# Linear attention ahead of two mixtures of experts: another order on VectorE, and the routing logits in four column groups

## The chip, the cores and the metric
The kernel is one program on one core of a Trainium2 chip. The metric is the device time of the program in microseconds (us), median of the runs; beside it stands one profiled execution, whose trace gives every row below. The engines are TensorE (PE in the rows, its weight loads PEld), VectorE (DVE), ScalarE (ACT), GpSimd (POOL) and the DMA queues, which SP and POOL feed.

## What is computed
```python
# 8 batches, 8 heads, 576 positions, 64 dims; d_feat = 128
def phi(x):
    proj = x @ w_phi
    proj = proj - max(abs(proj), axis=-1)
    return concat([exp(proj), exp(-proj)])
q_p, k_p = phi(q), phi(k)
kv, z = k_p.T @ v, sum(k_p)
attn = (q_p @ kv) / (q_p @ z + 1e-06)
# 4608 rows of 512; 8 experts, 512 -> 1024 -> 512; twice
logits = x @ w_gate; e = argmax(logits)
out[rows of e] = gate_w * [sigmoid(x @ w_output_gate)[e]] * (relu(x @ w1[e]) @ w2[e])
```
The factor with the sigmoid is in the first mixture only.

## The kernel before
**Attention.** The 64 heads are worked in 32 pairs; a batch is four pairs, p = 0 to 3. Products that need full precision are made of a high and a low part (fp32r): `hi_part` on ScalarE copies q or k to the high part, `lo_part` on VectorE subtracts it, and `project` on TensorE runs three matmuls per block (L1122 to L1124). Index 0 is the queries, 1 the keys. `guard` on VectorE reduces the projection to its largest absolute value (L773) and subtracts that (L778); it also frees the PSUM area that both projections share, so the queries' projection waits for the keys' guard and the other way round. `k_features` and `q_features` on ScalarE are the exponentials, the queries' after `q_transpose`. `sum_kv` (L1148, L1153) makes kv and z in PSUM, `kv_copy` (VectorE, L783) takes it out, `kv_transpose`, `kvT_copy` (ScalarE, L572) and `kv_gate` (L1169) multiply it with the gate weights, and `kv_gate_copy` (VectorE, L787) puts that beside kv. `numerator` (L1181, L1185) then gives, in one PSUM tile per head, numerators, divisor and unnormalised logits; `divide` (L796 to L798) divides them into `x_new`. `numerator` of a pair waits for the divisions of the pair before it.

**Routing.** When a batch's four pairs are divided, its rows are routed while the next batch is computed. VectorE does `logits_sum` (L803), `route_choose` (argmax, L808 to L832), `route_gate`, `route_scale` and, after TensorE's `ranks` (L1195, L1197) and `rank_copy`, `route_places`, which gives the positions `pos_i` (L864). ScalarE copies `x_new` to `x_old` in two parts (`copy_batch`, L580) and does `gate_exp`. POOL then sends the rows with five indirect DMAs (L483) to where each expert's rows are gathered. `x_old` is single, so part 0 of `copy_batch` waits until the sends of the batch before have landed.

**Order.** Every engine's order is written out by hand and each waits on semaphores, in order. ScalarE in pair i: queries' high part of pair i+1, query features, keys' high part of i+2, `kvT_copy`, key features of i+1. SP loads q, k, v two pairs ahead, writes `nobody_row` to the gathered area during batches 0 and 1, and loads four weight pieces of 1 MB, one in the last pair of each of batches 2 to 5. In the last batch ScalarE also makes the high part of the first expert's weights, one piece behind each pair (L589), and POOL subtracts the low part (L494), two pieces ahead of the sends of the last batch but one and two behind them.

**Experts.** Units of 256 rows run through an expert's two products (L1274 to L1276, L1288 to L1290) on TensorE. In the first mixture each unit also routes the rows of the unit before: `next_T` (L1245) transposes them, `next_logits` (L1252) multiplies them with `wg2`, 512 by 8, in fp32, 8 products of 128 rows by 128 by 8, and `next_ranks` follows.

Of the kernel before, what the change touches and what calls it, by code (L numbers as in the profile page):

```python
# [33 lines left out]
P = 128  # L34
# [4 lines left out]
def build_program(nc, qk_in, v_in, v_last_in, consts_in, w12, out, B, H, S, D, E):  # L39
    FEAT = P  # L40
    HEADS = B * H
    TOK, DM = out.shape
    FF = w12.shape[1] // (2 * DM // P)
    KT = DM // P
# [16 lines left out]
    Q = P // NQ  # L61
# [11 lines left out]
    with ctx:  # L73
# [10 lines left out]
        wg2 = consts[:, 3 * FEAT + KT * 2 * GW:3 * FEAT + KT * 2 * GW + KT * E].rearrange("p (k e) -> p k e", e=E)  # L84
        w_phi_hi, w_phi_lo = [sb(f"w_phi_{n}", [P, 3, FEAT], F32R) for n in ("hi", "lo")]
        ident = sb("ident", [P, P])
        before = sb("before", [P, P], BF16)
# [202 lines left out]
        HP = H // 2  # L290
# [252 lines left out]
        def _(act):  # L543
# [9 lines left out]
            def k_features(i, first=False):  # L553
                act.wait_ge(s_shift[1], i + 1)
                if not first:
                    act.wait_ge(s_kv, i)
                a.activation(k_feat[:, 0, :, :], shift[1][:, :, :], ACT.Exp)
                a.activation(k_feat[:, 1, :, :], shift[1][:, :, :], ACT.Exp, scale=-1.0).then_inc(s_kfeat, 1)
# [15 lines left out]
            def copy_batch(b, part):  # L574
                tiles = (slice(0, 2), slice(2, RT))[part]
                if part == 0:
                    act.wait_ge(s_x, H * (b + 1))
                    if not (isinstance(b, int) and b == 0):
                        act.wait_ge(s_sent, 16 * RT * b)
                copy = a.activation(x_old[:, tiles, 0:DM].rearrange("p t (c d) -> p t c d", d=2 * D),  # L580
                                    x_rows[:, tiles, :, GW + 1:GW + 1 + 2 * D], ACT.Copy)
                if part == 1:
                    copy.then_inc(s_xold, 1)
# [16 lines left out]
            def gate_exp(b):  # L600
                act.wait_ge(s_sub, b + 1)
                a.activation(expd[:, :, :], shifted[:, :, :], ACT.Exp).then_inc(s_expd, 1)
                act.wait_ge(s_zsel, b + 1)
                a.activation(ezs[:, :], zsel[:, :], ACT.Exp, scale=-1.0).then_inc(s_ezs, 1)

            def pairs(b, first, last):
                for p in range(HP):
                    i = b * HP + p
                    par = p % 2
                    very_first = first and p == 0  # L610
                    more = not (last and p == HP - 1)
                    if more:
                        hi_part(0, i + 1, 1 - par, b * (HP // 2) + ((p + 1) // 2 + 1))
                    if not first and p == 0:
                        copy_batch(b - 1, 0)
                    for c in range(CH):
                        q_features(i, c, very_first)
                    if not (last and p >= HP - 2):
                        hi_part(1, i + 2, par, b * (HP // 2) + (p // 2 + 2))
                    if not first and p == 0:  # L620
                        copy_batch(b - 1, 1)
                    kvT_copy(i)
                    if not first and p == 1:
                        gate_exp(b - 1)
                    if more:
                        k_features(i + 1)
                    if last:
                        split_hi(p, -1, 1)

# [100 lines left out]
        def _(dve):  # L730
# [32 lines left out]
            def lo_part(which, i, par):  # L763

                dve.wait_ge(s_qkhi[which], i + 1)
                v_.tensor_tensor(qk_lo[:, which, :], qk[:, par, which, :], qk_hi[:, which, :],  # L766
                                 ALU.subtract).then_inc(s_qklo[which], 1)

            def guard(which, i, first=False):

                proj = ps_proj_start if first and which == 0 else ps_proj
                dve.wait_ge(s_proj[which], i + 1)
                v_.tensor_reduce(gmax[which][:, :], proj, axis=AX, op=ALU.max,  # L773
                                 apply_absolute_value=True).then_inc(s_gmax[which], 1)
                dve.wait_ge(s_gmax[which], i + 1)
                if not first:
                    dve.wait_ge((s_tr, s_kfeat)[which], i * (CH, 1)[which])
                v_.tensor_tensor(shift[which][:, :, :], proj, gmax[which][:, :].unsqueeze(2).to_broadcast([P, PL, FEAT]),  # L778
                                 ALU.subtract).then_inc(s_shift[which], 1)
# [5 lines left out]
            def kv_gate_copy(i):  # L785
                dve.wait_ge(s_kvg, i + 1)
                v_.tensor_copy(kv_sb[:, :, :, 0:GW], ps_kvg).then_inc(s_kvgsb, 1)  # L787
# [13 lines left out]
            def logits_sum(b):  # L801
                dve.wait_ge(s_x, H * (b + 1))
                v_.tensor_reduce(lg[:, :, :], x_new[:, :, :, 0:GW].rearrange("p t h e -> p t e h"), axis=AX,  # L803
                                 op=ALU.add).then_inc(s_lgsb, 1)
# [30 lines left out]
            def route_gate(b):  # L835

                fresh()
                dve.wait_ge(s_hot, b + 1)
                link(v_.tensor_tensor(work[:, :, :], onehot[:, :, :], lg[:, :, E:2 * E], ALU.mult))
                v_.tensor_reduce(zsel[:, :], work[:, :, :], axis=AX, op=ALU.add).then_inc(s_zsel, 1)  # L840
# [38 lines left out]
            def pairs(b, first, last):  # L879
                for p in range(HP):  # L880
                    i = b * HP + p
                    more = not (last and p == HP - 1)
                    if more:
                        guard(1, i + 1)
                        lo_part(0, i + 1, 1 - p % 2)
                    if not first:
                        if p == 0:
                            logits_sum(b - 1)
                        elif p == 1:
                            route_gate(b - 1)  # L890
                        elif p == 2:
                            route_scale(b - 1)
                    kv_copy(i)
                    if not (last and p >= HP - 2):
                        lo_part(1, i + 2, p % 2)
                    kv_gate_copy(i)
                    if more:
                        guard(0, i + 1)
                    if not first and p == 1:
                        rank_copy(b - 1)  # L900
                    divide(i, b, p, 0)
                    divide(i, b, p, 1)
                    if not first:
                        if p == 0:
                            route_choose(b - 1)
                        elif p == 2:
                            route_places(b - 1)
                            if last:
                                rows_here(0)

            dve.wait_ge(s_wphi_hi, 1)
            v_.tensor_tensor(w_phi_lo[:, :, :], w_sb[:, :, :], w_phi_hi[:, :, :], ALU.subtract).then_inc(s_wphi_lo, 1)
# [11 lines left out]
            with dve.Fori(1, B - 1) as b:  # L924
                pairs(b, False, False)
            pairs(B - 1, False, True)
            logits_sum(B - 1)
            route_choose(B - 1)
            route_gate(B - 1)
# [176 lines left out]
        def _(pe):  # L1106
# [93 lines left out]
            def pairs(b, first, last):  # L1200
                for p in range(HP):
                    i = b * HP + p
                    par = p % 2
                    loads = b * (HP // 2) + (p // 2 + 1)
                    more = not (last and p == HP - 1)
                    very_first = first and p == 0
                    if more:
                        project(1, i + 1)
                    q_transpose(i, 0)
                    q_transpose(i, 1)  # L1210
                    sum_kv(i, par, loads, 0, very_first, b if not first and p == 2 else None)
                    sum_kv(i, par, loads, 1, very_first, None)
                    q_transpose(i, 2)
                    if more:
                        project(0, i + 1, range(0, 2))
                    kv_transpose(i)
                    if more:
                        project(0, i + 1, range(2, 4))
                    kv_gate(i, p)
                    if more:  # L1220
                        project(0, i + 1, range(4, RT))
                    if not first and p == 1:
                        ranks(b - 1)
                    numerator(i, 0, very_first)
                    numerator(i, 1, very_first)
# [13 lines left out]
            for l in range(2):  # L1239
# [8 lines left out]
                def next_logits(u):  # L1248
                    pe.wait_ge(s_yTsb, u * 2)
                    for t in range(2):  # L1250
                        for k in range(KT):
                            last = t_.matmul(ps_L[:, t, :], yT[:, t, k, :], wg2[:, k, :], start=(k == 0), stop=(k == KT - 1))  # L1252
                    last.then_inc(s_L, 1)

                def next_ranks(u):
# [171 lines left out]
```

## Time and profile before
| | |
|---|---|
| median of 3 runs | 1434.76 us (1433.84 to 1435.88) |
| the profiled execution | 1434.53 us, span 1432.8 us |
| TensorE busy / VectorE / ScalarE / POOL | 1350.8 / 836.8 / 538.5 / 187.4 us |
| mean granted TensorE clock | 0.975 |
| chain that ended last, by engine | PE 78%, DVE 8%, issue 5%, DMA 3% |

The attention lasts to 421 us, the first expert matmul is at 438 us and the second mixture begins at about 955 us. Busy time of an engine says what its work takes; what bounds a stage is read from its waits.

### The profile page before, as it was taken

The numbers are of one execution on the slowest core, as the hardware profiler recorded it, in microseconds if no ns is written. First come the engines' busy times: TensorE is split into PE (matmuls) and PEld (weight loads), VectorE is DVE, ScalarE is ACT, GpSimd is POOL, SyncE is SP. The second block draws the span as 40 slices with busy tenths as digits, with TensorE's granted clock in tenths as the row PEclk, the third lists the DMA queues.
The fourth block names the chain that finished last, engine by engine and source line by source line (L and its number), as shares of the span: only waits on it lengthen the run. The fifth ranks groups of instructions, "written<-read, shape, count | busy, mean of one in ns | idle before, by whom it ended". The sixth has DMA issues, their size and how long they took to land.

```text
span 1432.8 us, 33480 instructions
## 1 busy us (share of the span) xinstructions
PE 1350.8 (94%) x12481; PEld 1233.3 (86%) x12482; DVE 836.8 (58%) x1694; ACT 538.5 (38%) x798; POOL 187.4 (13%) x169
## 2 busy tenths in 40 slices
PE   6999898899877999999999999979999999999996
PEld 6898888888767989999889988979888888999985
DVE  6878887887877354636664646345255355354332
ACT  4545555545543242414351433223143242133111
POOL 1001110110245001010011011022111111010100
PEclk9999999999988999999999999989999999999998
DMA  3544433442325145132354150133144441244211
GB/s 109 173 147 117 146 99 109 139 146 82 100 65 212 45 148 173 29 132 69 140 171 142 43 175 25 53 137 130 52 160 155 157 162 40 58 157 151 59 31 36
DMA packets 128190, 160.24 MB, mean 112 GB/s; under 512 B 54028, under 2 KB 101132, under 8 KB 119952
## 3 DMA queue, kind: packets, MB, share of 16 engines
q1 hardware_dynamic: 116560, 126.11, 28.9%
q0 software_dynamic: 11440, 33.25, 6.2%
q8 instruction: 28, 0.46, 0.1%
q10 hardware_dynamic: 144, 0.28, 0.1%
q14 instruction: 18, 0.15, 0.0%
HBM read 120.95 MB, written 43.70 MB: 115 GB/s over the span
## 4 chain that ended last, share of the span: by engine, by line
PE 78%; DVE 8%; issue 5%; DMA 3%; ACT 2%; POOL 1%; SPq 1%; DVEq 0%; ACTq 0%; POOLq 0%
PE ps L1274 10%; PE ps L1276 10%; PE ps L1275 10%; PE ps L1288 10%; PE ps L1289 9%; PE ps L1290 9%; PE ps L1185 3%; PE ps L1252 3%; DVE gmax L773 2%; DMA routed<-x_old,pos_i 2%; PE ps L1122 2%; PE ps L1124 1%; PE ps L1123 1%; PE ps L1245 1%; POOL routed L483 1%
## 5 line engine op out<-in xcount | busy, mean ns | idle before, releaser
L1274 PE MATMUL ps<-xT_hi,w_hi 128*128 128x256 f32 x1184 | 342.2, 289 | 10.5 <-DVE xT_lo L1003 9.8
L1276 PE MATMUL ps<-xT_lo,w_hi 128*128 128x256 f32 x1184 | 336.9, 285 | 0.0
L1275 PE MATMUL ps<-xT_hi,w_lo 128*128 128x256 f32 x1184 | 336.9, 285 | 0.0
L654 ACT ACTIVATE hT_hi<-ps 128x512 fp32r<-128x512 f32 x148 | 88.5, 598 | 520.1 <-PE ps L1276 520.0
L1015 DVE SCALAR_TENSOR_TENSOR hT_lo<-ps,hT_hi 128x512 fp32r<-128x512 f32 x148 | 102.2, 690 | 274.2 <-ACT hT_hi L654 271.4
L1274 PEld LDWEIGHTS ps<-xT_hi,w_hi 128*128 128x128 f32 x1184 | 228.9, 193 | 14.5 <-issue 11.1
L1288 PE MATMUL ps<-w_hi,hT_hi 128*128 128x512 f32 x592 | 232.4, 393 | 0.0
L1289 PE MATMUL ps<-w_lo,hT_hi 128*128 128x512 f32 x592 | 230.7, 390 | 0.0
L1290 PE MATMUL ps<-w_hi,hT_lo 128*128 128x512 f32 x592 | 230.3, 389 | 0.0
L1275 PEld LDWEIGHTS ps<-xT_hi,w_lo 128*128 128x128 f32 x1184 | 229.0, 193 | 0.9
L1276 PEld LDWEIGHTS ps<-xT_lo,w_hi 128*128 128x128 f32 x1184 | 228.8, 193 | 0.0
L870 DVE TENSOR_TENSOR w_lo<-w_raw,w_hi 128x2048 fp32r<-128x2048 f32 x60 | 136.8, 2280 | 20.8 <-ACT w_hi L589 20.5
L1036 DVE TENSOR_SCALAR ys<-ps,meta 128x512 f32<-128x512 f32 x80 | 60.0, 750 | 125.9 <-PE ps L1290 124.5
L1290 PEld LDWEIGHTS ps<-w_hi,hT_lo 128*128 128x128 f32 x592 | 111.1, 188 | 23.5
L1288 PEld LDWEIGHTS ps<-w_hi,hT_hi 128*128 128x128 f32 x592 | 111.3, 188 | 21.3
L1289 PEld LDWEIGHTS ps<-w_lo,hT_hi 128*128 128x128 f32 x592 | 111.3, 188 | 21.1
L589 ACT ACTIVATE w_hi<-w_raw 128x2048 fp32r<-128x2048 f32 x64 | 122.0, 1906 | 0.0
L1122 PE MATMUL ps<-w_phi_hi,qk_hi 128*128 128x256 f32 (+1 forms) x320 | 99.3, 310 | 23.5 <-DVE qk_lo L766 19.0
L483 POOL DMA_INDIRECT routed<-ys_out,pos_i x42 | 50.6, 1205 | 454.2 <-DVE pos_i L999 447.8
L483 POOL DMA_INDIRECT out<-ys,id_i x44 | 55.8, 1268 | 394.3 <-DVE ys L1036 329.1
L773 DVE TENSOR_REDUCE gmax<-ps 128x9 f32<-128x1152 f32 x64 | 86.9, 1358 | 17.7 <-PE ps L1124 14.0
L567 ACT ACTIVATE q_feat<-ps 128x512 f32<-128x512 f32 (+1 forms) x96 | 47.3, 492 | 128.0 <-PE ps L1136 128.0
(182 smaller groups left out, 2174.8 us busy)
## 6 DMA issues: line engine op xcount, KB each, us to landing
w_raw<-w SPq DMA_DIRECT2D x64, 1024.0 KB, 6.7
qk<-qk_in SPq DMA_DIRECT2D x64, 320.0 KB, 4.0
xs<-routed SPq DMA_DIRECT2D x156, 128.0 KB, 3.2
vv<-v_in SPq DMA_DIRECT2D x32, 256.0 KB, 3.2
routed<-nobody_row SPq DMA_DIRECT2D x20, 264.0 KB, 3.7
v_last<-v_last_in SPq DMA_DIRECT2D x32, 64.0 KB, 2.7
xs<-routed SPq DMA_DIRECT2D x24, 64.0 KB, 3.5
out<-ys,id_i POOLq DMA_INDIRECT x44
```

Of the source, the lines that this page charges most:

```text
L483: g.indirect_dma_start(dst, bass.IndirectOffsetOnAxis(index, 0), src, None, bounds_check=last, oob_is_err=False).then_inc(done, 16)
L589: a.activation(w_hi[1 - par][:, cols], w_raw[1 - par][:, cols], ACT.Copy).then_inc(s_whi, 1)
L773: v_.tensor_reduce(gmax[which][:, :], proj, axis=AX, op=ALU.max, apply_absolute_value=True).then_inc(s_gmax[which], 1)
L870: v_.tensor_tensor(w_lo[1 - par][:, cols], w_raw[1 - par][:, cols], w_hi[1 - par][:, cols], ALU.subtract).then_inc(s_wlo, 1)
L1015: v_.scalar_tensor_tensor(hT_lo[:, 2 * q:2 * q + 2, 0:w * P], h_block(q, w), 0.0, hT_hi[:, 2 * q:2 * q + 2, 0:w * P], ALU.max, ALU.subtrac ...
L1122: t_.matmul(o, qk_hi[:, which, rows], w_phi_hi[:, w, :], start=True, stop=False)
L1274: t_.matmul(o, hi[:, k, cols], xT_hi[:, k, 0:w * P], start=(k == 0), stop=False)
L1275: t_.matmul(o, lo[:, k, cols], xT_hi[:, k, 0:w * P], start=False, stop=False)
L1276: last = t_.matmul(o, hi[:, k, cols], xT_lo[:, k, 0:w * P], start=False, stop=(k == KT - 1))
L1288: t_.matmul(ps_Y[t], hT_hi[:, f, rows], hi[:, f, :], start=(f == 0), stop=False)
L1289: t_.matmul(ps_Y[t], hT_hi[:, f, rows], lo[:, f, :], start=False, stop=False)
L1290: last = t_.matmul(ps_Y[t], hT_lo[:, f, rows], hi[:, f, :], start=False, stop=(f == FT - 1))
```

## The change
VectorE's and ScalarE's instructions are put in another order around each pair, TensorE's `ranks` come one pair later, and each 128-row logits product of the experts' stage becomes four of 32 rows. `HP` is 4, `Q` is 32, `P` is 128.
```diff
 scalar: pairs()
-                    if not first and p == 0:
-                        copy_batch(b - 1, 0)
                     for c in range(CH):
                         q_features(i, c, very_first)
                     if not (last and p >= HP - 2):
                         hi_part(1, i + 2, par, b * (HP // 2) + (p // 2 + 2))
-                    if not first and p == 0:
-                        copy_batch(b - 1, 1)
                     kvT_copy(i)
-                    if not first and p == 1:
-                        gate_exp(b - 1)
                     if more:
                         k_features(i + 1)
+                    if not first and p == 0:
+                        copy_batch(b - 1, 0)
+                        copy_batch(b - 1, 1)
+                    if not first and p == 2:
+                        gate_exp(b - 1)
                     if last:
                         split_hi(p, -1, 1)
 vector: pairs()
+                    before = not (first and p == 0)
                     if more:
+                        lo_part(0, i + 1, 1 - p % 2)
                         guard(1, i + 1)
-                        lo_part(0, i + 1, 1 - p % 2)
-                    if not first:
-                        if p == 0:
-                            logits_sum(b - 1)
-                        elif p == 1:
-                            route_gate(b - 1)
-                        elif p == 2:
-                            route_scale(b - 1)
+                    if before:
+                        divide(i - 1, b, (p - 1) % HP, 0)
                     kv_copy(i)
                     if not (last and p >= HP - 2):
                         lo_part(1, i + 2, p % 2)
+                    if before:
+                        divide(i - 1, b, (p - 1) % HP, 1)
+                    if not first and p == 2:
+                        route_gate(b - 1)
                     kv_gate_copy(i)
                     if more:
                         guard(0, i + 1)
-                    if not first and p == 1:
+                    if first:
+                        continue
+                    if p == 0:
+                        logits_sum(b - 1)
+                    elif p == 1:
+                        route_choose(b - 1)
+                    elif p == 2:
                         rank_copy(b - 1)
-                    divide(i, b, p, 0)
-                    divide(i, b, p, 1)
-                    if not first:
-                        if p == 0:
-                            route_choose(b - 1)
-                        elif p == 2:
-                            route_places(b - 1)
-                            if last:
-                                rows_here(0)
+                        route_scale(b - 1)
+                    else:
+                        route_places(b - 1)
+                        if last:
+                            rows_here(0)
 vector: after the last pair
+            for hh in range(2):
+                divide(HEADS // 2 - 1, B - 1, HP - 1, hh)
             logits_sum(B - 1)
 tensor: pairs()
-                    sum_kv(i, par, loads, 0, very_first, b if not first and p == 2 else None)
+                    sum_kv(i, par, loads, 0, very_first, b if not first and p == 3 else None)
...
-                    if not first and p == 1:
+                    if not first and p == 2:
                         ranks(b - 1)
 tensor: next_logits()
                         for k in range(KT):
-                            last = t_.matmul(ps_L[:, t, :], yT[:, t, k, :], wg2[:, k, :], start=(k == 0), stop=(k == KT - 1))
+                            for c in range(0, P, Q):
+                                last = t_.matmul(ps_L[c:c + Q, t, :], yT[:, t, k, c:c + Q], wg2[:, k, :],
+                                                 start=(k == 0), stop=(k == KT - 1))
```

## Rows read from the trace of the kernel before
**Rows 1.** Four stretches: length, PE, PEld, DVE, ACT, POOL busy (count), PEclk, DMA share, GB/s.
```profile
62.24:115.22 52.98, 49.17 (x777) 45.97 (x776) 41.78 (x80) 27.68 (x48) 5.02 (x5) 0.94 0.59 186
115.22:368.88 253.66, 232.12 (x3882) 216.53 (x3881) 207.03 (x396) 136.68 (x240) 24.32 (x25) 0.99 0.41 118
368.88:421.20 52.32, 46.40 (x747) 43.17 (x746) 37.54 (x76) 30.04 (x46) 13.15 (x7) 0.90 0.16 50
438.31:955.00 516.69, 514.66 (x3452) 468.40 (x3452) 273.28 (x681) 176.71 (x241) 63.22 (x54) 0.99 0.32 102
```
**Rows 2.** Waits of TensorE, 62 to 421 us: total, times, longest.
```profile
PE ps L1122 <- DVE qk_lo L766: 12.2, 13, 3.6
```
**Rows 3.** Timeline of a pair of batch 0: start, duration, instruction, idle before.
```profile
39.92 0.15 DVE L796 TENSOR_SCALAR den<-ps 128x5 f32<-128x5 f32 x1
40.15 0.36 PE L1122 MATMUL ps<-w_phi_hi,qk_hi 128*128 128x256 f32 x1
40.83 0.15 DVE L796 TENSOR_SCALAR den<-ps 128x5 f32<-128x5 f32 x1
...
42.08 1.36 DVE L773 TENSOR_REDUCE gmax<-ps 128x9 f32<-128x1152 f32 x1 [0.25 <-PE ps L1124]
...
44.74 0.81 DVE L766 TENSOR_TENSOR qk_lo<-qk,qk_hi 128x640 fp32r<-128x640 f32 x1
...
46.80 0.82 DVE L766 TENSOR_TENSOR qk_lo<-qk,qk_hi 128x640 fp32r<-128x640 f32 x1 [0.90 <-ACT qk_hi L551]
...
47.95 0.23 DVE L787 COPY kv_sb<-ps 128x64 f32<-128x64 f32 x1 [0.33 <-PE ps L1169]
...
51.21 0.36 PE L1122 MATMUL ps<-w_phi_hi,qk_hi 128*128 128x256 f32 x1
```
**Rows 4.** Timeline of first sends and of the copy behind, batches 3 and 6.
```profile
206.78 0.97 POOL L483 DMA_INDIRECT routed<-x_old,pos_i  x1 [44.33 <-DVE pos_i L864]
...
219.51 1.07 ACT L580 ACTIVATE x_old<-x_new 128x1024 f32<-128x1024 f32 x1 [5.77 <-DMA routed<-x_old,pos_i]
...
359.51 0.17 DVE L864 CAST pos_i<-pos 128x5 int32<-128x5 f32 x1
360.50 0.97 POOL L483 DMA_INDIRECT routed<-x_old,pos_i  x1 [45.25 <-DVE pos_i L864]
...
371.10 1.06 ACT L580 ACTIVATE x_old<-x_new 128x1024 f32<-128x1024 f32 x1 [3.63 <-DMA routed<-x_old,pos_i]
```
**Rows 5.** Timeline of the last batch and of what follows it.
```profile
381.19 4.59 POOL L494 TENSOR_TENSOR w_lo<-w_raw,w_hi 128x2048 fp32r<-128x2048 f32 x1 [14.61 <-ACT w_hi L589]
...
382.99 2.84 DVE L810 TENSOR_TENSOR shifted<-lg,top 128x40 f32<-128x40 f32 x1
...
415.96 0.99 POOL L483 DMA_INDIRECT routed<-x_old,pos_i  x1 [14.40 <-DVE pos_i L864]
...
422.08 8.98 POOL L494 TENSOR_TENSOR w_lo<-w_raw,w_hi 128x2048 fp32r<-128x2048 f32 x2
...
423.78 7.34 DVE L810 TENSOR_TENSOR shifted<-lg,top 128x40 f32<-128x40 f32 x1
423.84 2.45 ACT L580 ACTIVATE x_old<-x_new 128x1024 f32<-128x1024 f32 x2 [4.84 <-DMA routed<-x_old,pos_i]
```
**Rows 6.** Small matmuls: one line's summary (min/median/max ns), then timelines.
```profile
L1252 PE MATMUL ps<-consts,yT x336: 170/256/362, 472.8 to 954.2; 128*128 128x8 f32 x168
...
472.81 1.84 PE L1252 MATMUL ps<-consts,yT 128*128 128x8 f32 x16
...
419.63 1.30 PE L1185 MATMUL ps<-kv_sb,q_feat 128*64 128x81 f32 x31
420.76 0.44 PE L1181 MATMUL ps<-kv_sb,q_feat 128*64 128x81 f32 x4
...
187.89 0.27 PE L1195 MATMUL ps<-onehot,ones 128*128 128x8 bf16 x5
...
205.82 0.20 PEld L1148 LDWEIGHTS ps<-v_last,k_feat 128*64 128x64 f32 x4 [0.17 <-issue]
```

## The prediction
> **What bounds the kernel now.** I first cut the span at the starts of TensorE's key projections (L1122), since one such start opens each of the 32 pairs of heads, and read the stretches by engine [rows 1]. The expert stage after 438 us has TensorE busy 514.66 of 516.69 us: whatever matmul time is taken out there comes off the end. The attention stage does not look like that. Its first three whole pairs, in batch 0 where VectorE routes nothing, take 11.06 us each (40.15 to 51.21 in [rows 3]); batches 2 to 6 take 253.66 us for 20 pairs, 12.68 each, batch 1 takes 52.98 for four and the last batch 52.32. So VectorE's order, not TensorE's work, costs some 1.6 us a pair. The waits of TensorE name part of it: 12.2 us for `qk_lo` [rows 2]. Then I followed one clean pair [rows 3] and what ScalarE waits for at the head of a batch [rows 4].
>
> **The pair under the new order.** Offsets are from the key projection's start T (40.15 in [rows 3]). The keys' guard starts at +1.93 and holds VectorE 2.66 us; then come the queries' low part at +4.59 and `kv_copy`. The keys' low part can't start before +6.65 (46.80), as it waits for ScalarE's high part; the gate copy is at +7.80 (47.95), the matmuls behind it take the 3.26 us to the next T.
> - Queries' low part first: it fills time in which VectorE waits for the projection, 0.74 us that the key guard no longer has behind it. The query projection then waits only for the key guard and for TensorE's own 5.46 us. In a clean pair that is nothing; in routed pairs it gives back the wait above.
> - Divisions one pair later: one takes 0.91 us (39.92 to 40.83 in [rows 3]). The first fits into the 0.75 us that the low part has left, about 0.2 us over, and VectorE would anyway wait for the keys' high part afterwards. The second stands between the keys' low part and the gate copy: 6.65 + 0.74 + 0.91 = 8.30 instead of 7.80. What queues behind the gate copy is the numerator, so a pair gets 0.50 longer: 11.56 us. Batch 0 had 11.06 three times and loses 1.5 us. In the third pair of a batch the routing's gate step (two small operations, 0.46) stands in front of the gate copy too: 12.02.
> - Routing steps, all behind the query guard: each takes 1.1 to 1.5 us, the low part 0.74, and TensorE's projection covers 1.93 from T. At most 0.1 is left over, and the slack of TensorE's 3.5 us between projections hides it. Cost nothing; without that cover about 1.3 us a pair.
> - Ranks one pair later: same matmuls, and in that pair TensorE waits for the gate copy anyway. Nothing.
> - Both batch copies together behind the key features: they leave the way of `kvT_copy`, where the second half (1.5 us) held it. That helps the first pair of a batch.
>
> **Where the stall goes.** The places, and with them POOL's five sends, move from the third pair to the end of the fourth. Today the positions are out at 359.51, the first send at 360.50, and the copy that has to wait for all five starts at 371.10 [rows 4]: 10.6 us after the first send; in batch 3, with a weight piece on the queues, 206.78 to 219.51, 12.7, ScalarE idling 5.8. Without other loads it was 415.96 to 423.84 by [rows 5], where the first send lies 6.1 ahead of the split at 422.08: 7.9 us. After the change the positions come 1.1 us into the first pair, the sends begin at +2.1, clear of the weight piece, which goes out in the fourth pair; the pair's loads start 1.5 us later against the sends than in that row, so I take 10.0 between the bounds 7.9 and 12.7: landed at +12.1. ScalarE wants to copy at +9.2. It waits, copies for 2.45 us [rows 5], then makes the queries' high part (0.74), which is queued behind: +15.3, that is 3.75 into the second pair. VectorE's low part, now ahead of the key guard, waits for it with the guard behind it: 3.75 + 0.74 + 2.66 = 7.2 plus latency, where TensorE wants 5.46. The second pair of batches 2 to 6 is therefore some 1.75 us longer: 13.3. At 7.9 there would be no stall, at 12.7 one of 4.5.
>
> A batch then takes 11.56 + 13.3 + 12.02 + 11.56 = 48.4 against 50.73: 11.6 us off in five. Two of the five hold a stretch at half the TensorE clock (mean grant 0.99 over the 253.66 us), about 3.4 us; the new stall is about as long as those that preceded them, so I count that gain as not won: 8.2. Batch 1 (no earlier send to wait for, but its key load is late behind the `nobody_row` writes) I put at 48.1 against 52.98: 4.9 off.
>
> **Last batch.** POOL's split of the weights and VectorE's small subtraction don't run together: the split runs 381.19 to 385.78, L810 starts at 382.99 and takes 2.84 instead of 0.2; at 423.78 another takes 7.34, until the split that began at 422.08 is over [rows 5]. L796 and L798, which read PSUM, aren't held. The Trainium skill (GPSIMD Engine Reference, the table of specifications) states that GpSimd shares its SBUF interfaces with VectorE instructions that have two SBUF inputs; the trace agrees, L810 being such a one. The low part `qk_lo<-qk,qk_hi` has two SBUF inputs like L810. In the first pair ScalarE now copies until +14.5, splits a weight piece (1.9), and only then makes the high part, ready 5.6 us into the second pair, when POOL's split (from +4.9 for 4.6) is running: the low part goes at +9.5, the key guard ends at +13.0, a stall of 7.6 with the clock falling. With the rest of the pair at half clock as today, that pair is about 22 us against the 19.3 there is now from the block of L810. The third pair gets 0.4 more, as the choice of experts meets the second split's end; the fourth has no projections and stays at 8.95. The batch: 11.56 + 22 + 12.4 + 8.95 = 54.9, 2.6 slower. Behind it, the sends begin some 1.7 us before TensorE's end instead of 5.2 before, so the last two splits end at +14.4 instead of +9.9; of VectorE's chain behind them, 7.2 us to the first expert matmul today, about 2.1 is done before. +14.4 + 5.1 = 19.5 against 17.1: 2.4 slower.
>
> Attention in sum: -1.5 + 4.9 + 8.2 - 2.6 - 2.4 = 6.6 us won.
>
> **Logits in four groups.** L1252 ran 336 matmuls, 16 in each of 21 units, at (1.84 - 0.26) / 15 = 0.106 us each: 1.70 us a unit, all on TensorE's path [rows 6]. Each waits for 128 columns of weights. With four groups there are 64 of 32 columns. For groups the attention's numerators show what happens: four of L1181 in one group take (0.44 - 0.23) / 3 = 0.070 each, 31 of L1185 in two groups (1.30 - 0.23) / 30 = 0.036 each: the groups run fully side by side. A group's step for 32 columns is a quarter of 0.106 plus some ns, 0.031; 64 / 4 x 0.031 = 0.50 us. Going over to grouped weights costs 0.17 idle [rows 6], counted both ways: 0.84 in all. Won 0.86 x 21 = 18 us. The other bound: the bf16 matmuls of the ranks, 8 columns wide like these, go at (0.27 - 0.17) / 4 = 0.025 each. If each matmul takes its 0.025 whatever its group, 64 take 1.6, with the changes of grouping 1.94: 5 us lost. I take the first, as L1185 is the nearest row: fp32, grouped, and its starts within a step lie closer than 0.025.
>
> The Trainium skill (TensorEngine Tiling (Array Packing), Instruction Overhead) warns against this change: each matmul carries about 60 cycles, and a tiling factor shouldn't be taken from a dimension that is already small. An estimate from that figure is 64 x 60 cycles at 2.4 GHz, 1.6 us, no gain.
>
> **Sum.** 6.6 + 18 = 24.6 off the profiled execution's own 1434.53 us (span 1432.8 and 1.7 around it), which equals the median 1434.76 within 0.3: 1410 us.
>
> **Rivals.**
> 1. The matmul rate of 0.025 holds across groups: logits 5 us dearer, attention 6.6 won, 1433 us. For it: no row shows matmuls sustained faster than 0.025. Against: L1185.
> 2. The stall goes to the sends and takes the clock with it, slower than before. ScalarE's late high part makes the second pair of each middle batch as long as the 19.3 us of the last batch today, whose query projection was 3.7 us late: 6 us more in each of five batches, 30 in all, 1440 us. It decides from 4.9 us more per batch on, that is sends landing beyond about +14.5. For it: 12.7 us was seen with a weight piece beside. Against: that piece is no longer beside.
> 3. The sends land early (7.9) and the copies hide: no stall in five second pairs, 8.7 more won, 1401 us.
>
> **Numbers.** Forecast 0.50 (its own range 1402 to 1419), rival 1 0.20, rival 2 0.10, rival 3 0.15, 0.05 for other. A difference within 0.2% (2.9 us) can't be told from none. Faster 0.80 (forecast, rival 3, a part of rivals 1 and other), same 0.08, slower 0.12. Range 1398 to 1432.
>
> **What would show it.** Right: pairs of batch 0 near 11.5 with the gate copy at +8.3; TensorE's wait for `qk_lo` gone but for second pairs; L580 idle for the sends some 3 us, 12 us into a first pair; L1252 64 rows in under 0.9 us. Wrong: L1252 units of 1.6 us or more; second pairs over 17 us; key guards that start late in the other pairs, which would mean that routing isn't covered.

## The result and the profile after

The changed kernel takes 1424.12 us (median of 5, 1422.15 to 1426.71), the one before 1434.76 beside it: ratio 0.9932, 95% interval 0.9912 to 0.9953. It is 10.6 us faster where 24.6 were forecast. The profiled execution, the slowest of the five, took 1426.71 us with a span of 1425.0, 7.8 less than the span before, and the traces divide these 7.8: the expert stage gives 18.6, the attention stage takes 10.8.

The stretches that answer to [rows 1]: batch 0's three whole pairs, batch 1, batches 2 to 6, the last batch, from TensorE's last attention matmul to the first of the experts, the experts to 946 us. Columns as there.

```profile
28.92:63.65 34.73, 32.84 (x568) 31.43 (x567) 27.34 (x44) 18.41 (x33) 0.00 (x0) 1.00 0.34 104
63.65:113.57 49.92, 46.70 (x778) 44.15 (x777) 39.98 (x75) 27.38 (x48) 0.00 (x0) 0.97 0.56 178
113.57:371.52 257.95, 237.46 (x3882) 224.90 (x3881) 205.52 (x396) 136.76 (x240) 27.27 (x25) 0.95 0.39 116
371.52:429.80 58.28, 47.28 (x747) 44.47 (x746) 42.57 (x82) 29.92 (x46) 16.65 (x10) 0.85 0.16 50
429.80:449.09 19.29, 0.69 (x21) 0.64 (x21) 18.36 (x34) 4.01 (x6) 13.77 (x7) 0.57 0.79 288
449.09:946.00 496.91, 493.67 (x4460) 443.40 (x4460) 272.83 (x685) 176.48 (x242) 65.85 (x54) 1.00 0.33 106
```

Batches 2 to 6 are longer than before, 257.95 us against 253.66, with the granted clock at 0.95 in place of 0.99. What TensorE waits for, 60 to 440 us, in answer to [rows 2] (total, times, longest):

```profile
PE ps L1125 <- DVE shift L777: 17.2, 7, 6.1
PE ps L1188 <- DVE kv_sb L786: 11.9, 22, 0.6
PE ps L1139 <- ACT q_feat L568: 3.5, 3, 2.2
```

The wait for `qk_lo` is gone. In its place stands the shift of the keys' guard, seven times and 17.2 us in all, ahead of the query projection (L1125). The second row is the 0.5 us a pair that the second division costs. It shows in a pair of batch 0, from 28.92 on, against [rows 3]:

```profile
28.92 0.36 PE L1125 MATMUL ps<-w_phi_hi,qk_hi 128*128 128x256 f32 x1
30.89 1.36 DVE L772 TENSOR_REDUCE gmax<-ps 128x9 f32<-128x1152 f32 x1 [1.39 <-PE ps L1127]
...
36.76 0.58 DVE L797 TENSOR_TENSOR x_new<-ps,den 128x405 f32<-128x405 f32 x1
37.26 0.21 DVE L786 COPY kv_sb<-ps 128x64 f32<-128x64 f32 x1
...
40.47 0.39 PE L1125 MATMUL ps<-w_phi_hi,qk_hi 128*128 128x256 f32 x1
```

The gate copy is 8.34 us into the pair (forecast 8.30), the pair takes 11.55 (forecast 11.56). Now the first pair of batch 4, key projection at 217.42, and the second, at 229.09, which [rows 4] answer to:

```profile
219.10 1.18 POOL L483 DMA_INDIRECT routed<-x_old,pos_i  x1 [43.83 <-DVE pos_i L863]
...
229.09 0.39 PE L1125 MATMUL ps<-w_phi_hi,qk_hi 128*128 128x256 f32 x1
...
230.16 2.46 ACT L580 ACTIVATE x_old<-x_new 128x1024 f32<-128x1024 f32 x2 [3.56 <-DMA routed<-x_old,pos_i]
...
232.52 0.72 ACT L551 ACTIVATE qk_hi<-qk 128x640 fp32r<-128x640 f32 x1
233.28 0.82 DVE L765 TENSOR_TENSOR qk_lo<-qk,qk_hi 128x640 fp32r<-128x640 f32 x1 [3.34 <-ACT qk_hi L551]
234.02 1.35 DVE L772 TENSOR_REDUCE gmax<-ps 128x9 f32<-128x1152 f32 x1
...
235.41 1.36 DVE L777 TENSOR_TENSOR shift<-ps,gmax 128x1152 f32<-128x1152 f32 x1
...
236.91 0.36 PE L1125 MATMUL ps<-w_phi_hi,qk_hi 128*128 128x256 f32 x1 [2.24 <-DVE shift L777]
```

This is the whole chain: the sends land 11.1 us after the first was issued, ScalarE copies, only then makes the queries' high part; VectorE has idled 3.34 us for it while the key guard stood behind, and the query projection goes 7.82 us into the pair instead of 5.34. And the pair ends 16.96 us after it began, 9.14 behind that projection, where the other pairs need 6.3: from 238.1 to 244.9, that is for 6.8 us of the pair, TensorE runs at half clock. The same in batch 2, whose second pair is the longest:

```profile
125.23:143.27 18.04, 14.54 (x191) 13.66 (x189) 11.85 (x23) 9.21 (x14) 0.00 (x0) 0.81 0.21 62
```

A granted clock of 0.81 over 18.04 us is 6.8 us at the lower level (1.2 GHz) and the rest at 2.4. The second pairs of batches 2 to 6 take 18.04, 15.30, 16.96, 15.33 and 15.93 us, 81.6 in sum; all their other pairs take 11.6 to 12.0. In the clock's record of the five batches there are 27.3 us at the lower level, in stretches of 3.4 or 6.8, one in each second pair; before there were 6.8. The first sends go out 1.7 to 1.8 us into the first pair, and the copy starts 11.1 us behind them in the mean, 12.0 in batch 2 and 10.0 in batch 6. Batch 6 is the mildest stall, with its second pair from 331.93 to 347.86:

```profile
321.94 1.18 POOL L483 DMA_INDIRECT routed<-x_old,pos_i  x1 [43.85 <-DVE pos_i L863]
...
331.92 2.46 ACT L580 ACTIVATE x_old<-x_new 128x1024 f32<-128x1024 f32 x2 [2.48 <-DMA routed<-x_old,pos_i]
...
338.68 0.36 PE L1125 MATMUL ps<-w_phi_hi,qk_hi 128*128 128x256 f32 x1 [1.17 <-DVE shift L777]
...
331.93:347.86 15.93, 14.47 (x190) 13.67 (x190) 11.96 (x23) 9.29 (x14) 0.00 (x0) 0.79 0.24 67
```

The last batch and what follows, in answer to [rows 5]:

```profile
389.11 4.51 POOL L494 TENSOR_TENSOR w_lo<-w_raw,w_hi 128x2048 fp32r<-128x2048 f32 x1 [9.20 <-ACT w_hi L589]
389.69 4.62 DVE L765 TENSOR_TENSOR qk_lo<-qk,qk_hi 128x640 fp32r<-128x640 f32 x1 [5.73 <-ACT qk_hi L551]
...
397.11 0.55 PE L1125 MATMUL ps<-w_phi_hi,qk_hi 128*128 128x256 f32 x1 [6.11 <-DVE shift L777]
...
432.71 9.54 DVE L812 TENSOR_TENSOR code<-code,rev 128x40 f32<-128x40 f32 x1
433.21 8.98 POOL L494 TENSOR_TENSOR w_lo<-w_raw,w_hi 128x2048 fp32r<-128x2048 f32 x2
```

The low part is held by POOL's split, as forecast; the second pair takes 23.32 us. Behind TensorE's end at 429.80 it is L812, a product of two tiles in SBUF, that is held for 9.54 us, until both splits are over. The logits, in answer to [rows 6] (the trace counts two matmuls for each fp32 product: 16 for the 8 before, 64 for the 32 now), first the timeline of one unit, then the group of instructions of all 21 (busy, mean ns of one):

```profile
482.96 0.72 PE L1256 MATMUL ps<-consts,yT 128*32 128x8 f32 x64
483.62 0.39 PE L1279 MATMUL ps<-xT_hi,w_hi 128*128 128x256 f32 x1
```

```profile
L1256 PE MATMUL ps<-consts,yT 128*32 128x8 f32 x1344 | 15.2, 178 | 0.7 <-ACT yT L662 0.7
```

The 64 matmuls of a unit start within 0.547 us, in steps of 0.032 us that hold four starts, 6 or 7 ns apart in the first half of the unit and unevenly behind it; with 0.209 ahead of them and 0.106 behind, a unit costs 0.86 us. Before it was 1.82 by the same count (1.589, 0.120 and 0.112), so 0.96 less, 21 times: 20 us, of which 18.6 show in the stage.

### The profile page after: what moved, and what is told of

It is laid out like the page before. It is cut to its first block, busy times and chain, and to the rows that moved or that the text cites. A ratio compares the mean times of both kernels' runs of the same rounds, so it can differ in the third digit from the quotient of the medians.

```text
span 1425.0 us, 35495 instructions
## 1 busy us (share of the span) xinstructions
PE 1334.0 (94%) x13489; PEld 1217.0 (85%) x13490; DVE 838.9 (59%) x1694; ACT 537.4 (38%) x798; POOL 193.5 (14%) x169
## 4 chain that ended last, share of the span: by engine, by line
PE 79%; DVE 6%; issue 5%; DMA 3%; ACT 3%; SPq 1%; POOL 1%; DVEq 0%; POOLq 0%; ACTq 0%
PE ps L1279 10%; PE ps L1281 10%; PE ps L1280 10%; PE ps L1293 10%; PE ps L1294 9%; PE ps L1295 9%; PE ps L1188 4%; PE ps L1156 2%; PE ps L1125 2%; DMA routed<-x_old,pos_i 2%; PE ps L1139 2%; PE ps L1127 1%; PE ps L1126 1%; DVE gmax L772 1%; PE ps L1248 1%
## 5 line engine op out<-in xcount | busy, mean ns | idle before, releaser
L1279 PE MATMUL ps<-xT_hi,w_hi 128*128 128x256 f32 x1184 | 342.3, 289 | 12.5 <-DVE xT_lo L1006 11.9
L1279 PEld LDWEIGHTS ps<-xT_hi,w_hi 128*128 128x128 f32 x1184 | 228.6, 193 | 17.3 <-issue 13.3
L1295 PEld LDWEIGHTS ps<-w_hi,hT_lo 128*128 128x128 f32 x592 | 111.2, 188 | 23.4
L1125 PE MATMUL ps<-w_phi_hi,qk_hi 128*128 128x256 f32 (+1 forms) x320 | 101.9, 318 | 27.5 <-DVE shift L777 20.6
L1188 PE MATMUL ps<-kv_sb,q_feat 128*64 128x81 f32 x2048 | 98.0, 251 | 13.2 <-DVE kv_sb L786 13.2
L1188 PEld LDWEIGHTS ps<-kv_sb,q_feat 128*64 128x64 f32 x2048 | 87.8, 149 | 17.0 <-DVE x_new L797 12.6
```

Source lines behind the costliest of these rows:

```text
L1125: t_.matmul(o, qk_hi[:, which, rows], w_phi_hi[:, w, :], start=True, stop=False)
L1188: last = t_.matmul(ps_num[hh][c, t, :], q_feat[:, half, 2 * t + hh, c], kv, start=(half == 0), stop=(half == 1))
L1279: t_.matmul(o, hi[:, k, cols], xT_hi[:, k, 0:w * P], start=(k == 0), stop=False)
L1295: last = t_.matmul(ps_Y[t], hT_lo[:, f, rows], hi[:, f, :], start=False, stop=(f == FT - 1))
```

## The experiments

Medians of 4 to 11 executions, each against executions of the kernel before on the same chip, whose medians are 1433.3 to 1435.0 us. A second pair is the one in which the first sends of a batch land.

**Logits alone**, the order as before.

```
-last = t_.matmul(ps_L[:, t, :], yT[:, t, k, :], wg2[:, k, :], ...)
+for c in range(0, P, Q):
+    last = t_.matmul(ps_L[c:c + Q, t, :], yT[:, t, k, c:c + Q], wg2[:, k, :], ...)
```

> The kernel before with only the logits in four column groups. Theory A (the logits step was right, the attention order costs): a unit's logits take 0.86 us instead of 1.82 in the changed kernel's trace, 21 units, so 20 us off the before: about 1415 us, below the changed kernel. Theory B (part of the expert stage's 18.6 us came from the new order ahead of it, such as weights or rows that were there earlier): less than 15 us off, 1420 us or more.

1418.27 us, 0.9890 (0.9868 to 0.9912): 15.8 us less by the ratio, 15.1 by the medians. Two of the stage's 21 units were not shortened (25.2 and 25.3 us against 24.4 for their neighbours): there TensorE waits for VectorE's `hT_lo` instead.

**Order alone**, the logits in one group.

```
-for c in range(0, P, Q):
-    last = t_.matmul(ps_L[c:c + Q, t, :], yT[:, t, k, c:c + Q], wg2[:, k, :], ...)
+last = t_.matmul(ps_L[:, t, :], yT[:, t, k, :], wg2[:, k, :], ...)
```

> The changed kernel with the logits in one piece again, so the new order alone. Theory A: it is slower than before, by the 10.8 us by which the first expert matmul came later (449.09 against 438.31): about 1444 us. Theory B: the order is neutral or a gain as forecast, 1428 to 1436 us, and the logits gave only some 10.

1441.79 us, 1.0062 (1.0043 to 1.0081): the order by itself makes the kernel 8.9 us slower by the ratio, 8.5 by the medians. Its second pairs take 17.07, 15.20, 16.18, 15.16 and 17.02 us, so the logits have no part in them. The two ratios multiply to 0.9951, which the intervals can't tell from 0.9932.

**Two column groups** of 64 in place of four of 32.

```
-for c in range(0, P, Q):
-    last = t_.matmul(ps_L[c:c + Q, ...
+for c in range(0, P, 2 * Q):
+    last = t_.matmul(ps_L[c:c + 2 * Q, ...
```

> The changed kernel with the logits in two column groups of 64. Theory A (groups run side by side, each waits for its own columns of weights): 32 matmuls in 16 steps of 0.056, some 0.9 us and 0.3 for the changes of grouping, 1.2 a unit against 0.86 with four: 7 us slower than the changed kernel, about 1431 us. Theory B (a fixed time per matmul sets the rate, and four groups already run at it): two groups with half as many matmuls are as fast or faster, 1418 to 1424 us.

1431.52 us, 0.9978 (0.9969 to 0.9987). A unit of the trace, 32 matmuls:

```profile
478.77 1.10 PE L1256 MATMUL ps<-consts,yT 128*64 128x8 f32 x32
```

The starts take 0.903 us, 0.058 for each step of two; 1.24 us a unit with what lies around. So a step costs by the columns of weights of one group (0.112, 0.058 and 0.032 us for 128, 64 and 32), and the groups run side by side. A fixed time for each matmul would have made two groups as fast as four or faster; they are 7.4 us slower.

**Both copies behind the queries' high part**, at the head of the second pair.

```
     hi_part(0, i + 1, ...)
+if not first and p == 1:
+    copy_batch(b - 1, 0)
+    copy_batch(b - 1, 1)
 for c in range(CH):
     q_features(i, c, very_first)
...
-if not first and p == 0:
-    copy_batch(b - 1, 0)
-    copy_batch(b - 1, 1)
```

> The changed kernel with both copies of a batch moved behind the queries' high part at the head of the second pair. Theory A (the second pairs of batches 2 to 6 lose by the copies, which wait for the sends and stand ahead of the high part): query projections of second pairs start near +5.5 instead of +6.8 to +8.9, no half clock there, those pairs near 12 instead of 15.3 to 18.0, and 5 to 8 us off the last batch: 20 to 26 us off, about 1400 us. Theory B (the sends themselves, by their load on the queues, or the divisions make second pairs long): second pairs stay over 15, at most 5 us off.

1399.06 us, 0.9755 (0.9735 to 0.9775), 25 us less than the changed kernel. The copies still wait for the sends:

```profile
ACT x_old L580 <- DMA routed<-x_old,pos_i: 15.9, 5, 3.7
```

but the second pairs take 12.11, 11.70, 11.66, 12.16 and 11.66 us, and batches 1 to 6 have no stretch at half clock.

**Second division ahead of the keys' low part**, everything else as changed.

```
 kv_copy(i)
+if before:
+    divide(i - 1, b, (p - 1) % HP, 1)
 if not (last and p >= HP - 2):
     lo_part(1, i + 2, p % 2)
-if before:
-    divide(i - 1, b, (p - 1) % HP, 1)
```

> The changed kernel with the second division between kv_copy and the keys' low part instead of behind that low part. Theory A (VectorE idles there for the keys' high part, and the second division behind it makes the gate copy 0.5 us late): pairs of batch 0 at 11.06 to 11.1 instead of 11.56, some 27 pairs 0.5 shorter, 10 to 14 us off: about 1412 us. Theory B (TensorE or ScalarE sets the pair, the division is hidden): no change, 1422 to 1426 us.

1421.6 us, 0.9921 (0.9900 to 0.9941). Batch 0's pairs take 10.92, 10.93 and 10.83 us in place of 11.56, the clean pairs of later batches 11.1 to 11.5; the 0.5 us of the gate copy is real. But the second pairs become 18.39, 14.14, 17.40, 17.13 and 17.78, 3.3 us more in sum, with 30.7 us of half clock for 27.3, so that batches 2 to 6 give 3.4 us and not the 10 of 0.5 in each pair. The copies still start 12.5 to 13.4 us into the first pair: a stall ends at the sends, however short the pairs around it. The second pair of batch 3 (14.14) has no half clock behind it.

**Both of these together**: the two diffs above.

> The changed kernel with both: copies behind the queries' high part, and the second division ahead of the keys' low part. Theory A (the early division shortens each pair by 0.5 to 0.6 us, and in the run with it alone the second pairs gave most of that back, because the sends took as long as before and TensorE's clock fell for longer): with the copies out of the way the whole gain shows, 12 to 16 us below the run with the copies alone, 1384 to 1388 us, second pairs near 11.5. Theory B (the early division has something of its own that costs, such as a later keys' low part): second pairs grow again, 1396 to 1400 us.

1385.94 us, 0.9664 (0.9651 to 0.9678): with the stall gone the early division is worth 13.1 us, with the stall in place it was worth 2.5. The second pairs take 11.3 to 12.0 us.

**Twelve idle matmuls** on TensorE in each second pair, in front of the query projection, their result read by nobody.

```
+if not first and p == 1:
+    pe.wait_ge(s_qfeat, i * CH + 2)
+    for _ in range(12):
+        t_.matmul(bank(4, 2 * FEAT), w_phi_hi[:, 0, :], ..., start=True, stop=True)
```

> The changed kernel with 12 matmuls without use (128 by 128 by 256, result never read) in TensorE's stall of each second pair, in front of the query projection; nothing is taken away. Theory A (1 to 3 us of each long second pair come from the half clock behind the stall, not from the stall): no stretch at half clock in batches 2 to 6, second pairs at 13.3 to 14.8 instead of 15.3 to 18.0, about 10 us off: 1412 to 1416 us, with more work on TensorE. Theory B (the clock doesn't matter to these pairs, as VectorE and ScalarE set them, or falls anyway): 1424 us or up to 5 more.

1419.62 us, 0.9895 (0.9879 to 0.9910). Batches 2 to 6 in this trace:

```profile
113.12:361.96 248.84, 234.54 (x3943) 220.30 (x3941) 205.58 (x396) 136.30 (x240) 27.30 (x25) 1.00 0.40 120
```

The clock stays at 1.00 and the stretch is 9.1 us shorter, though the stall itself is still there: the query projections go 8.66, 8.35, 8.25, 8.06 and 8.34 us in. Behind them the pairs take 6.16 or 6.17 each, 30.8 in sum, against 9.17, 7.30, 9.14, 7.03 and 9.18 in the changed kernel, 41.8. The clock is 11.0 us of the 81.6. Two late second pairs without idle matmuls agree: the 14.14 of the run above with the division early alone and 14.26 in the run with two column groups have no half clock and take 6.24 and 6.23 us behind the query projection.

The medians differ by 4.5 us only. The changed kernel's profiled execution lies 2.6 above its median, and this trace's expert stage is 4.5 longer: TensorE pauses there for 2.75 us from 513.77 on, waiting for nothing that the profile shows, and 3.4 us at half clock follow. Why it pauses stays open.

**Queries' low part behind the guard again**, the first part of the change undone.

```
-lo_part(0, i + 1, 1 - p % 2)
 guard(1, i + 1)
+lo_part(0, i + 1, 1 - p % 2)
```

> The changed kernel with one part undone: the queries' low part stands behind the keys' guard again. Theory A, the low part ahead of the guard hands ScalarE's lateness (two copies waiting for the sends, then the high part) on to the guard and to TensorE: second pairs of batches 2 to 6 come back to 12 to 13 us with no half clock behind them, the other pairs grow by at most 0.1 us, 1410 to 1414 us. Rival: ScalarE's late features keep the second pairs at 15 us or more whatever VectorE's order, about 1424 us.

1406.9 us, 0.9800 (0.9786 to 0.9815): 17 us less than the changed kernel. The first send, the copies, and the second pair of batch 4 (at 220.99):

```profile
210.95 0.97 POOL L483 DMA_INDIRECT routed<-x_old,pos_i  x1 [41.60 <-DVE pos_i L863]
...
222.19 2.45 ACT L580 ACTIVATE x_old<-x_new 128x1024 f32<-128x1024 f32 x2 [3.25 <-DMA routed<-x_old,pos_i]
...
222.97 1.36 DVE L772 TENSOR_REDUCE gmax<-ps 128x9 f32<-128x1152 f32 x1 [0.94 <-PE ps L1127]
...
224.55 0.72 ACT L551 ACTIVATE qk_hi<-qk 128x640 fp32r<-128x640 f32 x1
225.63 0.81 DVE L765 TENSOR_TENSOR qk_lo<-qk,qk_hi 128x640 fp32r<-128x640 f32 x1
226.50 0.39 PE L1125 MATMUL ps<-w_phi_hi,qk_hi 128*128 128x256 f32 x1
```

ScalarE is as late as in the changed kernel (16.2 us of waits for the sends against 18.4, the sends 11.2 us from the first to the copy), but the guard runs while it copies, and when the guard ends the high part is there: projection 5.51 us in, second pairs 12.0 to 12.3, no half clock in the five batches. I had expected 1410 to 1414, and the other pairs to grow by 0.1 at most; they grow by 0.2 to 0.3.

**Sends a pair earlier**: the places in the third pair instead of the fourth.

```
     rank_copy(b - 1)
     route_scale(b - 1)
-else:
     route_places(b - 1)
```

> The changed kernel with the ranks' places (route_places) in the third pair of a batch and not the fourth, so that POOL's five sends and the two gathers start a pair earlier; nothing else moved. Theory A, the lateness of the sends makes ScalarE's copies wait and with them the queries' high part: the copies of the first pair find their rows landed and start without a wait about 9.2 us into the first pair, the second pairs of batches 2 to 6 take about 11.7 us (query projection at most 5.9 us in) in place of 15.3 to 18.0, no half clock behind them, the transition is some 2 to 7 us shorter, 1395 to 1402 us. Theory B, it is the copies' place in ScalarE's order, ahead of the queries' high part, that costs, landed or not: second pairs stay over 14 us and the kernel at 1415 to 1425.

1397.64 us, 0.9733 (0.9717 to 0.9750). The five batches:

```profile
113.56:349.58 236.02, 225.78 (x3881) 213.03 (x3881) 204.88 (x396) 136.90 (x240) 27.24 (x25) 1.00 0.42 127
```

21.9 us shorter than in the changed kernel. ScalarE doesn't wait for sends at all, second pairs take 11.65, fourth ones 11.9. So the copies' place, ahead of the high part, costs nothing once the rows have landed.

**The same, low part behind the guard**: the two diffs above together.

> The kernel with the places a pair earlier (1397.64 us), with the queries' low part back behind the keys' guard. The run before showed that the low part ahead costs 17 us where the sends are late. Theory A: that cost is only the hand-on of ScalarE's lateness; with the sends early there is nothing to hand on, and the low part ahead is worth the 0.2 to 0.4 us a pair by which the other pairs were longer without it (11.96, 12.2 and 11.9 against 11.66, 12.0 and 11.66): pairs of batches 2 to 6 at 12.0 to 12.2, a batch at 48.1 in place of 47.2, 1402 to 1405 us. Rival: the low part ahead is a loss by itself, and this kernel is as fast or faster, 1390 to 1398.

1396.25 us, 0.9739 (0.9721 to 0.9756): not to be told from the run above. In the five batches the low part ahead is worth 3 us (47.2 a batch against 47.8), and from the last batch to the first expert matmul it costs 3.9 (69.92 against 66.05). My theory A asked for 1402 to 1405 and is refuted on the whole kernel; the rival's number holds, but not its reason, since the pairs did become longer. What remains: ahead of the guard the low part costs 17 us with late sends and earns nothing in the whole kernel with early ones.

**Places earlier, on top of the copies behind and the division early**: the diff of the places on that kernel.

> The kernel with both copies behind the queries' high part and the division early, and besides with the ranks' places in the third pair. Theory A: the transition becomes some 7 us shorter since the last batch's rows are sent a pair earlier, and each third or fourth pair gives back about 0.4 us to the places' VectorE work: 1380 to 1384 us. Rival: the copies no longer waited for, the sends' time is hidden already and the change is worth nothing, within 2 us of 1386 or slower.

1383.5 us, 0.9637 (0.9623 to 0.9652): the fastest kernel here, 51 us under the one before. Against the kernel without this edit it is 2.4 us by the medians, and the two intervals just touch. The time lies in theory A's range, but not by its terms: from TensorE's last attention matmul to the first of the experts it is 4.6 us shorter and not 7, and batches 2 to 6 take as long as without the edit (227.4 against 227.2), as each fourth pair grows by 0.65. There the rival was right.

**POOL's third split of the last batch earlier**, ahead of the sends of the last batch but one, on the kernel with copies behind and division early.

```
-for c in range(PIECES // 2):
+for c in range(PIECES - 1):
...
-for c in range(PIECES // 2, PIECES):
-    split_lo_first(c)
+split_lo_first(PIECES - 1)
```

> As the run with both, and POOL's split of the third weight piece ahead of the sends of the last batch but one instead of behind them. Theory A (behind the attention VectorE is held until POOL's last split ends): only one split is left there, the first expert matmul comes 4 to 4.5 us earlier, 1380 to 1384 us. Theory B (the sends or the copies set that chain): within 1 us of the run with both.

1386.35 us, 0.9673 (0.9659 to 0.9686): no different from 0.9664. In the trace the first expert matmul comes 4.4 us earlier (407.10 against 411.51), but 2.2 of these are there when the last batch begins, before the edit acts. From TensorE's last attention matmul to the first of the experts it is 4.6 shorter, as theory A has it; the last batch is 2.4 longer, its second pair 17.13 against 14.10. The 2.2 that are left do not show in the medians; why is open.

## Why the prediction was wrong

By the prediction's own terms, in the traces (less is a gain):

| term | forecast | measured |
|---|---|---|
| batch 0 (start of batch 1) | +1.5 | +1.4 |
| batch 1 | -4.9 | -3.1 |
| batches 2 to 6 | -8.2 | +4.3 |
| last batch | +2.6 | +6.0 |
| to the first expert matmul | +2.4 | +2.2 |
| expert stage (logits) | -18 | -18.6 |
| sum | -24.6 | -7.8 |

- **The pair** was right: 11.56 and 12.02 forecast, 11.6 to 11.7 and 12.0 measured, gate copy at 8.34. Moving the second division ahead of the keys' low part gave its 0.5 to 0.7 a pair back. The low part ahead took the wait for `qk_lo` away as said and is worth 0.2 to 0.3 in a routed pair; in the whole kernel it earns nothing, by the two runs with the sends earlier.
- **The failed step** is "Where the stall goes". Its mechanism is what the trace shows, row for row: late sends, copies, high part, low part, guard, projection. Two sizes in it were wrong. The sends land 11.1 us after the first in the mean (10.0 to 12.0) and not 10.0, the copies begin 12.9 us into the pair in the mean (11.7 to 13.8) and not at 12.1, and in the mean the projection comes at 7.95 and not at 7.2. That is 0.75 a pair, about 4 us in five. The larger error is the clock. The prediction counted the 3.4 us of clock as not won because "the new stall is about as long as those that preceded them". It was counted from the two half-clock stretches in five batches before; the new stall had one behind it in every batch and twice as long in three. It made 27.3 us at the lower level where 6.8 were carried over, 11.0 us of time by the run with idle matmuls. Second pairs of 13.3 became 16.3, 15.1 us in sum; 3.4 of it had been allowed for, and the other pairs add 0.7: 12.4 of the 12.5 between forecast and measurement. Batch 6 shows that it is the clock: its sends land after 10.0 us as forecast and its projection comes at 6.75, ahead of the forecast 7.2, yet the pair takes 15.93 and not 13.3. And batch 2's 18.04 passes the 17 us that the prediction named as a sign of being wrong.
- **Batch 1** is 1.8 off: its third pair takes 14.23 us with 3.4 us of half clock, 12.6 in the order-alone run.
- **The last batch** is 3.4 off: its second pair 23.3 against 22, the rest 23.4 against 21.35, with 17.1 us of half clock in two stretches before TensorE's end.
- **The logits** came out as forecast in the sum, 18.6 for 18. A unit takes 0.86 us for the 0.84 forecast; before it was 1.82 and not 1.70, with what lies around the 16 counted. The 6 or 7 ns between starts across groups speak for [rows 6]'s grouped row and against rival 1. The Trainium skill (TensorEngine Tiling (Array Packing), Instruction Overhead) puts some 60 cycles on each matmul, an estimate of 1.6 us for 64; the trace disagrees, with 0.547 us from the first of 64 starts to the last, 8.7 ns each. The Trainium skill (TensorE: Matmul & The Clock Gate, The mechanism) has about 4 ns between the starts of packed tiles; the trace has 6 or 7 ns inside a step of four, somewhat more.
- **Rivals.** Rival 1 fell. Rival 2 had the right cause, stall and clock together, at less than its price: second pairs at 16.3 in the mean and not 19.3; with the logits' gain unchanged the kernel stays under the time before. Its condition was sends that land beyond 14.5 us into the pair; they landed at 11.7 to 13.8, and the clock fell already. Rival 3 fell, as the sends took 10.0 us or more and not 7.9. It put a kernel without the stall at 1401 us; the run with the sends a pair earlier, which has none in batches 2 to 6, took 1397.64.

## What to carry to other kernels

An instruction that waits for another engine shouldn't be moved ahead of one that doesn't need that engine, if the other engine can be late: the low part behind the guard hid the same late copies that ahead of it cost 17 us. When a forecast puts a new stall on TensorE, price the clock behind each of its places by the half-clock stretch that a like stall shows in the trace, and not by the mean over batches. Here that would have been 3.4 us at half clock in each of five pairs, by estimate up to 8.5 us lost, where 3.4 were allowed for and 11.0 measured. And ask of every transfer on the path when it was issued before asking who waits for it: one step of routing a pair earlier was worth 26 us, and 2.4 where copies and division had been moved already.

## What the hardware showed that was not expected

- Query projections 1.4 to 3.5 us late were followed by a stretch at half clock in all five batches of the changed kernel, and the length of the stretch (6.8, 3.4, 6.8, 3.4, 6.8 us) doesn't go by the lateness (3.5, 2.7, 2.5, 3.0, 1.4). Over the four kernels with this stall, as changed, order alone, division early and two column groups, 18 of 20 such pairs had one; the two without were 2.6 and 2.7 late. With the idle matmuls none of five had one, at a lateness of 2.7 to 3.3.
- fp32 matmuls in four column groups start every 8.7 ns in the mean. Going over to them costs 0.209 us ahead and 0.106 behind, against 0.120 and 0.112 in one group.
- POOL's subtraction in SBUF also holds an operation with one SBUF input. In the run with both copies behind the high part:

```profile
406.59 8.97 POOL L494 TENSOR_TENSOR w_lo<-w_raw,w_hi 128x2048 fp32r<-128x2048 f32 x2
410.93 0.20 DVE L849 TENSOR_REDUCE esum<-expd 128x5 f32<-128x40 f32 x1 [5.13 <-ACT expd L602]
411.16 4.43 DVE L850 TENSOR_SCALAR esum<-esum 128x5 f32<-128x5 f32 x1
```

The reduction L849 runs in 0.20 us while POOL splits; L850, with one input in SBUF and 0.17 us in the profile of the changed kernel, takes 4.43 and ends with the split. The Trainium skill (SBUF — State Buffer, SBUF: two separate sides) lets a VectorE operation in a mode with two ports contend too, beside those with two SBUF inputs; L850 being in such a mode would agree, but no run here shows the mode.
